# Attention steps taken two at a time, with a PSUM bank pair each and probabilities transposed in 64-row blocks

## The diff under test

The kernel's iterations from 6 on are grouped in units of two steps. In a unit TensorE does the value products of two steps (first those with whole 128-key blocks for both, then those with 64-key halves for both), the scores of two steps, five slots, the transposes of both steps, and the remaining slots. Unit 5 holds one step, and after its third slot come the transposes of steps 4 and 5. Each step of a pair has its own pair of PSUM banks, with the outputs in columns 0 to 127 and scores, later transposes, in the others. From step 4 on the probabilities are transposed as blocks of 64 rows, the two halves of the queries from two row groups into the two banks, and ScalarE evicts each step in one copy instead of two. Steps 0 to 3 have a bank pair each. ScalarE's and VectorE's streams are reordered to match, and `take_x` of ScalarE waits for the scores that share its step's banks.

```diff
+    TURNED_AT = ((3, 3), (5, 5))
...
-    there = [FC * sum(last_step(blk) + OUT <= it for blk in range(NBLK)) for it in range(LASTK)]
-    for it in range(LASTK):
-
-        spare = min(there[n] - 3 * (n - it) for n in range(it, LASTK))
-        pace = (it + 1 - FIRST) * (FC * (NBLK - 1) - 2) // (LASTK - FIRST)
-        begun.append(max(begun[-1], min(spare, pace, begun[-1] + 4)))
-
-    def slots(it):
-        return range(begun[it], begun[it + 1]) if it < LASTK else range(begun[LASTK], SLOTS + LAG)
+    units = [(it,) for it in range(FIRST + 1)] + [(it, it + 1) for it in range(FIRST + 1, LASTK, 2)]
+    LASTU = len(units) - 1
+    assert units[LASTU] == (STEPS, LASTK)
+
+    def unit_of(it):
+        return it if it <= FIRST else FIRST + 1 + (it - FIRST - 1) // 2
+
+    there = [FC * sum(unit_of(last_step(blk) + OUT) <= u for blk in range(NBLK)) for u in range(LASTU)]
+    for u in range(LASTU):
+
+        at, after = units[u][0], units[u + 1][0]
+        spare = min(there[n] - 3 * (units[n][0] - at) for n in range(u, LASTU))
+        pace = (after - FIRST) * (FC * (NBLK - 1) - 2) // (STEPS - FIRST)
+        begun.append(max(begun[-1], min(spare, pace, begun[-1] + 4 * len(units[u]))))
+
+    def slots(u):
+        return range(begun[u], begun[u + 1]) if u < LASTU else range(begun[LASTU], SLOTS + LAG)
+
+    def slots_by(it):
+
+        return slots(unit_of(it)) if it == units[unit_of(it)][-1] else ()
...
@@ -329,21 +346,21 @@
 
             return ps_x if t in (0, ST - 1) else ps_s[1]
 
+        def banks_of(s):
+
+
+            return (ps_ss, ps_o, ps_hh, ps_yy)[s] if s < EARLY else (ps_ss, ps_o)[s % 2]
+
         def scored_in(s):
-
-            return ps_y if s < EARLY and s % 2 else ps_s
-
-        def turned_in(s):
-
-            return ps_h if s < EARLY else ps_s
+            return banks_of(s)[:, :, P:512]
+
+        def turned_in(s, n):
+
+            per = 3 if place(s)[1] else 2
+            return banks_of(s)[:, n // per, P + n % per * P:P + (n % per + 1) * P]
 
         def valued_in(s):
-
-            return ps_yy if s == EARLY - 1 else ps_o
-
-        def turned_to(s):
-
-            return pT_last if s == EARLY - 1 else pT
+            return banks_of(s)[:, :, 0:P]
...
 
-                reach(pe, dve_s, 4 * (s if s > EARLY else s - 1))
-                if s - 2 >= EARLY:
-                    pe.wait_ge(act_t, s - 1)
+                if s >= EARLY:
+                    pe.wait_ge(act_t, s - 3 if s < EARLY + 2 else s - 1)
+                if s == EARLY + 1:
+                    pe.wait_ge(dve_xl, 2)
                 for j in range(2):
                     if s == 0 and j == 0:
                         pe.wait_ge(ld_pair, 32)
...
                 pe.wait_ge(dve_n, s + 1)
-
-                reach(pe, act_t, s)
+                a = prob[s % 2]
+                blocks = [(b, hh) for b in range(3 if i else 2) for hh in range(2)]
                 if s >= EARLY:
-                    pe.wait_ge(dve_s, 4 * min(s + 2, STEPS))
-                first, second = turned_in(s)
-                a = prob[s % 2]
-
-                at = P if i else 0
-                for hh in range(2):
-                    last = pe.transpose(first[:, hh * P:hh * P + R], a[0:R, hh, at:at + P], ident[0:R, 0:R])
-                if i:
-                    for hh in range(2):
-                        last = pe.transpose(first[:, (2 + hh) * P:(2 + hh) * P + R], a[0:R, hh, 0:P], ident[0:R, 0:R])
-                last.then_inc(pe_t0, 1)
-                for hh in range(2):
-                    last = pe.transpose(second[:, hh * P:hh * P + R], a[0:R, hh, P + at:2 * P + at], ident[0:R, 0:R])
+
+                    for n, (b, hh) in enumerate(blocks):
+                        for h in halves(g):
+                            r = slice(HP * h, HP * (h + 1))
+                            last = pe.transpose(banks_of(s)[:, h, P + n * HP:P + (n + 1) * HP], a[r, hh, b * P:(b + 1) * P],
+                                                ident[r, r])
+                    last.then_inc(pe_t, 1)
+                    return
+                for n, (b, hh) in enumerate(blocks):
+                    last = pe.transpose(turned_in(s, n)[:, 0:R], a[0:R, hh, b * P:(b + 1) * P], ident[0:R, 0:R])
+                    if n + 1 == len(blocks) // 2:
+                        last.then_inc(pe_t0, 1)
                 last.then_inc(pe_t, 1)
 
-            def values(s):
+            def product(s, j, h, hh, of, keys, b, start=False, stop=False):
+                q4 = place(s)[2]
+                return pe.matmul(valued_in(s)[hh * D:(hh + 1) * D, j, HP * h:HP * (h + 1)],
+                                 of[keys, 4 * q4 + 2 * j + hh, :], pT[s % 2][keys, 2 * b + hh, HP * h:HP * (h + 1)],
+                                 start=start, stop=stop, skip_group_check=True)
+
+            def values_before(s):
+
                 g, i, q4 = place(s)
                 if q4 == 0:
                     pe.wait_ge(ld_v[g % 3], v_loaded(g))
-                if s == EARLY - 1:
-
-                    pe.wait_ge(dve_s, 4 * EARLY)
-                else:
-
-                    reach(pe, dve_xl, s if s != EARLY else s - 1)
-                pT, out = turned_to(s), valued_in(s)
-                own, mid, low, high = v_nat[g % 3], v_mid[g % 3], slice(0, HP), slice(HP, P)
-
-                def product(j, h, hh, of, keys, weights, start=False, stop=False):
-                    return pe.matmul(out[hh * D:(hh + 1) * D, j, HP * h:HP * (h + 1)],
-                                     of[keys, 4 * q4 + 2 * j + hh, :], weights[keys, HP * h:HP * (h + 1)],
-                                     start=start, stop=stop, skip_group_check=True)
-
-                pe.wait_ge(act_t0, s + 1)
+                if s >= EARLY:
+                    pe.wait_ge(dve_xl, s - 1)
+                pe.wait_ge(act_t, s + 1)
                 if i:
-
                     for j in range(2):
-                        if j:
-                            pe.wait_ge(act_t, s + 1)
                         for h in halves(g):
                             for hh in range(2):
-                                product(j, h, hh, mid if h else v_nat[(g - 1) % 3], slice(0, P), pT[j][:, (1 - j) * 2 + hh, :],
-                                        start=h == 0)
-
+                                product(s, j, h, hh, v_mid[g % 3] if h else v_nat[(g - 1) % 3], slice(0, P), 2 * j, start=h == 0)
+
...
                         if h:
@@ -816,15 +828,17 @@
                         else:
                             of = mid if j else own
                         for hh in range(2):
-                            last = product(j, h, hh, of, high if j else low, pT[0][:, hh, :],
+                            last = product(s, j, h, hh, of, high if j else low, 1 if i else 0,
                                            start=i == 0 and h == 0, stop=bool(i) or h == 0)
                 if i == 0:
-
-                    pe.wait_ge(act_t, s + 1)
                     for j in range(2):
                         for hh in range(2):
-                            last = product(j, 1, hh, mid if j else own, high if j else low, pT[1][:, hh, :], stop=True)
+                            last = product(s, j, 1, hh, mid if j else own, high if j else low, 1, stop=True)
                 last.then_inc(pe_o, 1)
+
+            def values(s):
+                values_before(s)
+                values_own(s)
 
             def up(m):
                 blk, f = divmod(m, FC)
...
 
             scores(0)
             scores(1)
-            for it in range(LASTK + 1):
-                mine = slots(it)
-                if 0 <= it - OUT < STEPS and it >= FIRST:
-                    values(it - OUT)
+            for it in range(FIRST):
                 if it == 1:
 
                     scores(2)
                     scores(3)
-                elif FIRST <= it < STEPS:
-                    scores(it)
-                for m in mine[:2]:
-                    slot(m)
-                if 2 < it < FIRST:
+                if 2 < it:
                     keep_busy((3, 14)[it - 3])
                     if it == FIRST - 1:
 
@@ -998,12 +1005,28 @@
                     values(it - OUT)
                     if it == 3:
                         keep_busy(8)
-                if 0 <= it - 1 < STEPS and it != FIRST - 1:
+                if 0 < it < FIRST - 1:
                     transposes(it - 1)
                 if it == 2:
                     values(0)
                     scores(4)
-                for m in mine[2:]:
+            for u in range(FIRST, LASTU + 1):
+                its, mine = units[u], slots(u)
+                for it in its:
+                    values_before(it - OUT)
+                for it in its:
+                    values_own(it - OUT)
+                for it in its:
+                    if it < STEPS:
+                        scores(it)
+                turned = (FIRST - 1, FIRST) if u == FIRST else [it for it in its if it < STEPS]
+                begin = 0
```

(198 more changed lines are left out.)

19 lines of the change are left out of this document (6 added, 13 removed).

## The computation

```python
def _attn_ref(q, k, v):                # 4 batches, 8 heads, 576 tokens, head size 64
    scores = scale * np.matmul(q, k.transpose(0, 1, 3, 2))
    rel = pos[:, None] - pos[None, :]
    bias = slopes[:, None, None] * (-np.abs(rel))[None]
    scores = np.where((rel >= 0) & (rel < 128), scores + bias, -1e9)
    attn = np.exp(scores - scores.max(-1, keepdims=True))
    return np.matmul(attn / (attn.sum(-1, keepdims=True) + 1e-9), v)

def _moe_ref(x, w_in, w_out):          # x 2304 x 512, w_in 512 x 2048, w_out 2048 x 512
    h = x @ w_in
    return (h * np.clip(h + 3.0, 0.0, 6.0) / 6.0) @ w_out

def _moe2_ref(x, expert_emb, tau, w1, w2):
    expert_idx = argmax(unit(x) @ unit(expert_emb).T / tau)     # 1 of 8
    for e in range(8):
        out[mask] = gate_w[mask, None] * (np.maximum(x[mask] @ w1[e], 0.0) @ w2[e])
```

## Where the time went without the edit

| what | value |
|---|---|
| median time | 838.08 us (836.16 to 839.81) |
| profiled execution | 833.99 us, span 832.2 us |
| TensorE matmul (PE) busy | 817.5 us, 98% of the span |
| VectorE (DVE) busy | 477.2 us, 57% |
| ScalarE (ACT) busy | 396.7 us, 48% |
| chain that ended last | PE 93%, DVE 3%, DMA 2% |
| granted TensorE clock, mean | 0.999 of full speed |

### Profiler output for the unedited kernel

The page is one execution under the profiler, slowest core; times in us unless marked ns, Lnnn a source line. Parts: engine busy times, 40 slices in busy tenths (PEclk is TensorE's granted clock), DMA queues, the critical chain, the costliest instruction groups (busy, mean ns, idle before and its releaser), DMA issues.

```text
span 832.2 us, 19097 instructions
## 1 busy us (share of the span) xinstructions
PE 817.5 (98%) x6793; PEld 696.2 (84%) x6793; DVE 477.2 (57%) x1469; ACT 396.7 (48%) x1057; POOL 231.2 (28%) x261
## 2 busy tenths in 40 slices
PE   7999999999999999999999999999999999999996
PEld 5888888888888888888888888888888888888885
DVE  7765575665766757756565577775554435554000
ACT  5675555545455455454554436544334434443442
POOL 5992000000000000000000101286565556556532
PEclk9999999999999999999999999999999999999999
DMA  7774212102112011121000016584545444452100
GB/s 226 233 203 154 76 47 65 33 14 77 52 39 71 16 56 52 52 77 33 21 26 1 28 45 184 152 257 149 170 151 183 150 152 134 153 174 70 39 26 11
DMA packets 54429, 80.21 MB, mean 96 GB/s; under 512 B 11752, under 2 KB 28136, under 8 KB 54210
## 3 DMA queue, kind: packets, MB, share of 16 engines
q1 hardware_dynamic: 47986, 67.57, 26.5%
q0 software_dynamic: 4000, 11.29, 4.1%
q10 hardware_dynamic: 2352, 0.14, 0.3%
HBM read 69.51 MB, written 11.30 MB: 97 GB/s over the span
## 4 chain that ended last, share of the span: by engine, by line
PE 93%; DVE 3%; DMA 2%; issue 1%; ACT 0%; SPq 0%; POOL 0%; POOLq 0%; DVEq 0%; ACTq 0%
PE ps_h L852 24%; PE ps_y L869 22%; PE ps_h L1017 16%; PE ps_s L1060 16%; PE ps_out L797 4%; PE ps_s L755 3%; PE ps_out L1060 1%; PE ps_y L959 1%; DMA y_scratch<-gate_tok 1%; PE ps_out L959 1%; PE ps_s L774 1%; PE ps_s L780 1%; DVE arena L1417 1%; PE ps_s L777 1%; DMA en_all<-y_scratch,gather_ids 0%
## 5 line engine op out<-in xcount | busy, mean ns | idle before, releaser
L852 PE MATMUL ps_h<-x_hi,win_hi 128*128 128x256 f32 x576 | 165.6, 295 | 0.1
L852 PE MATMUL ps_h<-x_lo,win_hi 128*128 128x256 f32 x576 | 158.5, 283 | 0.0
L852 PE MATMUL ps_h<-x_hi,win_lo 128*128 128x256 f32 x576 | 158.3, 283 | 0.0
L1185 ACT CAST gated_hi<-gated 128x256 fp32r<-128x256 f32 x144 | 58.5, 406 | 137.5 <-PE ps_y L869 95.0
L1461 DVE TENSOR_TENSOR gated_lo<-gated,gated_hi 128x256 fp32r<-128x256 f32 x144 | 64.9, 450 | 100.4 <-ACT gated_hi L1185 100.4
L852 PEld LDWEIGHTS ps_h<-x_hi,win_hi 128*128 128x128 f32 x576 | 107.8, 190 | 8.3 <-issue 2.7
L869 PE MATMUL ps_y<-wout_hi,gated_hi 128*128 128x512 f32 x288 | 114.1, 396 | 0.0
L869 PE MATMUL ps_y<-wout_hi,gated_lo 128*128 128x512 f32 x288 | 113.8, 395 | 0.0
L869 PE MATMUL ps_y<-wout_lo,gated_hi 128*128 128x512 f32 x288 | 112.1, 389 | 0.0
L852 PEld LDWEIGHTS ps_h<-x_hi,win_lo 128*128 128x128 f32 x576 | 107.9, 191 | 2.3
L628 POOL MEMSET arena<- 128x64 bf16 x2 | 0.2, 152 | 390.5 <-DVE x_lo L1435 390.5
(11 more groups left out here) (245 smaller groups left out, 1530.9 us busy)
## 6 DMA issues: line engine op xcount, KB each, us to landing
arena<-in_moe_w SPq DMA_DIRECT2D x64, 512.0 KB, 4.6
arena<-in_v SPq DMA_DIRECT2D x40, 128.0 KB, 3.2
y_scratch<-y_sb SPq DMA_DIRECT2D x9, 512.0 KB, 4.1
en_all<-in_moe_w_in SPq DMA_DIRECT2D x16, 256.0 KB, 3.5
arena<-in_v SPq DMA_DIRECT2D x16, 256.0 KB, 3.2
en_all<-in_moe_w_out SPq DMA_DIRECT2D x16, 256.0 KB, 3.8
arena<-in_q SPq DMA_DIRECT2D x31, 128.0 KB, 2.4
arena<-in_k SPq DMA_DIRECT2D x31, 128.0 KB, 3.0
```

The lines of the kernel that those rows point to most:

```text
L852: last = pe.matmul(ps_h[m % 2][:, 0:TB], a[:, c, w], r[:, c, x], start=n == 0, stop=n == 3 * KC - 1)
L1185: act.copy(gh[m % 2][:], gate[:]).then_inc(act_gh, 1)
```

## Measured

The kernel needs nearly the same time, 0.29% more.

The changed kernel took 840.52 us (median of 20 runs, 835.78 to 842.69), the kernel before 838.12 us beside it. The ratio is 1.0029, 95% interval 1.002 to 1.0038: 2.4 us slower, where 10.5 us less were forecast.

The account below looks back on a forecast made before the run. The prediction took TensorE's matmuls to bound the stretch. Values and scores 8.5 us, transposes 2.4 and 1.4 us, sum about 12 us, less 2 us for waits on x, left about 10.5: 827.5 us, between 821.5 and 835.

Parts of the forecast that it names:

- only TensorE's own order and forms can move the end: In the stretch TensorE bounds, the chain is almost only its matmuls, without idle time; ScalarE's shorter copies are off the path.
- strongest way to the other side: TensorE waits in the first 80 us and at block starts; 12 us gained, 16 lost, 842 us; slower: chance 0.07.
- 0.47 us a pair: Values and scores of paired steps: fewer changes of matmul form save about 0.47 in each of 18 units, 8.5 us.
- 0.22 for the transposes of a full pair: 64-row transposes of two steps together take 1.09 us for 1.31, saving 0.22, in 11 pairs 2.4 us.
- 2.4 to 3.8 forecast: 64-row transposes: 2.4 us saved in 11 full pairs, 3.8 in all; four pairs of 64-row blocks save 1.4 us.
- The loss of 2 us where a token block's first `up` waits for x: ScalarE's copy of x waits for both steps' scores; some 0.4 us in up to five blocks, 2 us lost.

Follow-up runs that it names:

- VectorE edit: Changed kernel with the second step's normalisation ahead of the fourth slot's router dot products on VectorE: 827.62 us against 833.34 for the kernel before, ratio 0.9943.
- four variants: Edits of the changed kernel, ratios to the kernel before: second normalisation ahead of router work 0.9943, pairs beginning later 1.0007, both 0.9924, 128-row transposes 1.0066.

## Looking back

### Why the prediction was wrong

The forecast was 827.5 us, 821.5 to 835, and faster with a chance of 0.80. The measured time is 840.5 us, 2.4 us slower than before. Neither the direction nor the size came true.

**The main cause.** TensorE waits about 7 us for VectorE at the transposes. The change asks for the transposes of both steps after the fifth slot, and VectorE normalises the second step's probabilities only behind its fourth slot with the router's dot products, 0.7 to 0.8 us each. In eleven of 15 pairs the second step's set starts 0.2 to 1.3 us behind the first's last matmul, 7.8 us in all, where 0.06 each is usual. Two edits took the wait away, one on either side, and each took back more than the whole loss. With VectorE's normalisation moved ahead of that slot's router work the ratio to the kernel before was 0.9943 (0.9927 to 0.9959), and 0.8 us of late starts were left. With VectorE untouched and the transposes asked for one slot later it was 0.994 (0.9919 to 0.9962), with none. The changed kernel has 1.0029. On one chip, side by side, the changed kernel took 840.7 us and the one with later transposes 832.4.

**The step that failed.** The prediction said that "only TensorE's own order and forms can move the end", since TensorE had no idle time in the stretch. That was true of the order before, in which a step's transposes stood behind the second slot of the iteration after its scores, and its probabilities had been ready for 7 to 11 us. It isn't a property of the kernel. The change moved the point of asking nearer to VectorE's delivery, put two steps' scores and normalisations (four instructions of 0.2 to 0.3 us and a normalisation of 0.9 us, twice) into the same five slots, and left the router work where it was. VectorE was 57% busy on average; in slots with router work it has 0.42 + 0.43 + 2 x 0.8 us, its waits for ScalarE beside that, for 2.82 us of TensorE. The prediction named such a wait ("five slots must be ready before the transposes") only in its strongest way to the other side, at 842 us, but put it at the beginning of the kernel and at the starts of blocks, not in each pair, and gave all of that a chance of 0.07.

**What held.** The forecast reckoned that fewer changes of matmul form save 0.47 us a pair, for entries into and leavings from small products, and 0.22 for the transposes of a full pair. With the waits taken out of the sum, 15 pairs of the changed kernel gained 9.8 us at equal work, 0.65 each. Alone, the 64-row form of the transposes was worth 3.1 us by the ratios (1.0066 with whole-block transposes against 1.0029, from two chips), of which the traces place 1.2, for 2.4 to 3.8 forecast. The loss of 2 us where a token block's first `up` waits for x was sized too high: two places, 0.8 and 0.9 us from start to start against 0.2 usually, so 1.3 us.

**A term that was missing.** The first pair costs. At equal work the kernel with the VectorE edit alone is 2.2 us behind that before at the values of steps 6 and 7, and 1.4 us behind two steps later; the forecast had nothing for it. It is the same kind of wait: where pairing begins, TensorE waits 1.1 us for VectorE at an `up`, 1.4 us for the second step's normalisation, and 1.0 us for ScalarE's copy (0.80 us), as transposes and values of the same steps follow each other. With two iterations more of single steps the wait for the copy stood at the new place, and the ratio was 1.0007 instead of 1.0029 without the VectorE edit, 0.9924 instead of 0.9943 with it, the intervals overlapping both times. How much of the start can be had back is open; the traces with and without the later beginning differ by 0.3 us.

**What isn't the change's.** The first trace after shows 5.9 us more span than that of before, 3.9 of them behind the start of the last `up`: TensorE waits 3.7 us for the gather (1.5 before) and runs at a lower clock afterwards. The changed kernel in a second trace, on a chip where the kernel before takes 838.5 us, shows it again, and so does the kernel with later transposes, which is faster than that before; four variants on a chip where the kernel before takes 833.3 us wait 1.0 to 1.3 us there, at full clock, one of them with the changed kernel's order at this point and its waits. It seems to go with the chip, though no trace of the kernel before is at hand that has it; the 2.4 us of the medians, taken side by side, are the change's.

**The clock's part.** Not all of these 2.4 us are waits. On the chip of the second trace the mean granted clock was 0.993 over the changed kernel's ten executions and 0.995 over the 13 of the kernel before; if all work stretched in proportion, an estimate, that is 1.6 us. It doesn't hang on the waits at the transposes alone: with VectorE's normalisation moved ahead it was 0.996 against 0.998, with the later transposes 0.9935 against 0.995. Where in the executions the clock fell is known for the profiled ones only; what makes it fall more often in pairs is open.

With the main cause removed the kernel is 0.6% faster than before, some 5 us, not the 1.25% that the forecast gives. The start (2.2 us) and the lower clock (1.2 to 1.9 us by the same estimate) are most of what is left. The two traces at a mean granted clock of 0.999, of the kernel before and of that with the normalisation moved ahead, are 832.2 and 824.7 us long, 7.5 us apart.

### What to carry to other kernels

An engine without idle time bounds the order it has now, not the next one. For each place where a change makes the bounding engine ask earlier, or for two things at once, write down when the producer delivers in its own queue, with the stretch's load and not the span's average. If it is late by a fraction of a slot, as here, ask one slot later, or put the producer's wanted instruction ahead of work that nobody waits for; either one was worth three times the loss. Changes of matmul form are worth collecting: what a pair saved, 0.65 us, could be counted from neighbouring rows of the old chain to within a few hundredths.

### What the runs showed of the hardware

- Small matmuls after large ones enter with a cost, and large after small ones leave with one. Eight 64-row transposes cost 0.39 us when first and 0.25 when they follow others; the first `up` after them 1.63 us for 1.43. After 128-row transposes, in the kernel with those alone, `up` costs 1.43.
- A wait of 3.7 or 3.8 us at the gather was followed by a fall of the granted clock in all three traces that have it. In the first trace of the changed kernel the clock's mean was 0.78 from 520 to 525 us and 0.88 from 525 to 530, and six `down` matmuls took 2.56 us where they take 1.39. Waits of 1.0 to 1.5 us at the same place (the kernel before and four variants) were followed by none. Elsewhere short waits were: one of 1.07 us at 448 us in two of four traces that have it, at 1.6 us lost, and three of 1.0 to 1.4 us between 25 and 34 us in both traces of the changed kernel, though not in the traces with the VectorE edit alone and with later transposes, which have three of 1.0 to 1.4 us there too. The levels are full speed, 2.4 GHz, and half of it.
- The same program takes 833.3 us on one chip and 838.5 on another. Two profiles can differ by more than a change does; the ratio of runs on one chip is what counts.
